# Whole rows and whole weights, and expert 1's weight loads behind two row gathers

## The diff under test

A row of y_rows now is five pieces of 128: 512 features whole, 16 floats of difference, and an unused end that is zeroed once. The features are stored in the piece order, by permuting the columns of w_out when it is split, so w1 of experts 1 to 7 is loaded whole and only expert 0's stays spread. The units fetch their differences by five small gathers of their own. Expert 1's weight parts 1, 2 and 3 are loaded only when the rows of tile 2 (part 1) and tile 3 (parts 2 and 3) have landed. VectorE copies the unit's first rows behind the loop over expert 0's tiles instead of before it, and TensorE runs three chunks of the last tile's second product ahead of the first unit's transposes. The row stores are one DMA for a tile instead of three.

```diff
-PIECE_W = P + 4
-ROW = QUAD * PIECE_W
+DIFF = 16
+ROW = (QUAD + 1) * P
...
                 if f == TB:
                     sp.wait_ge(zeroed, 4)
+                    unused = ybuf.rearrange("(n p) d -> p n d", p=P)[:, :, DM + DIFF:]
+                    sp.dma_start(unused, zero[:, DM + DIFF - ROW:].unsqueeze(1).to_broadcast([P, NB, ROW - DM - DIFF])
+                                 ).then_inc(out_zero, 16)
...
             for n in range(QUANTA):
-                load_part(0, n)
+                if n < 2:
+                    load_spread(n)
+                else:
+                    load_part(0, n)
             store_diff(LAST - 1)
             store_y(LAST)
-            def load_weights(e):
-                for n in range(QUANTA):
-                    sp.wait_ge(w_lo, QUANTA * (e - 1) + n + 1)
-                    if n < 2:
-                        load_spread(e, n, n, raw_in[n])
-                    else:
-                        load_part(e, n)
-            load_weights(1)
-            store_diff(LAST)
+            for n in range(QUANTA):
+                if n == 2:
+                    store_diff(LAST)
+                sp.wait_ge(w_lo, n + 1)
+                if n > 0:
+                    sp.wait_ge(x_in, 16 * min(n + 2, 4))
+                load_part(1, n)
             for e in range(2, E):
                 for n in range(QUANTA):
...
-                    if n < 2:
-                        load_spread(e, n, n, uraw_in[n])
-                        continue
...
             pe.wait_ge(x_lo, last + 2)
+            second_product(last, range(0, 3))
             first_unit_x((0, 1))
-            second_product(last, range(0, 4))
+            second_product(last, range(3, 6))
             first_unit_x((2,))
-            second_product(last, range(4, FC2))
+            second_product(last, range(6, FC2))
...
-                round_ring(of_w_out(f), wout[0][:, f, :])
+                round_ring(of_w_out(f), by_piece(wout[0][:, f, :]), by_chunk)
...
+            def unit_exps(u):
+                act.wait_ge(u_din, 16 * UB * u + 16 * UB)
+                nc.scalar.activation(u_w[:, bass.ds(UB * u, UB)], u_diff[:, :, 0], ACT.Exp).then_inc(u_wexp, 1)
...
             part(QUANTA + 3)
-            for j in gathered(0):
-                order_rows(j)
             dve.wait_ge(plan_done, PLANNED)
             last = last_tile(dve)
             with dve.Fori(EARLY, last + 1) as g:
                 low_x(g + 1)
                 finish(g - 1)
                 low_h(g)
+            for j in gathered(0):
+                order_rows(j)
             unit_low_x(0, 0)
...
-                        low_ring(of_w_out(f), wout[1][:, f, :], wout[0][:, f, :])
+                        low_ring(of_w_out(f), by_piece(wout[1][:, f, :]), by_piece(wout[0][:, f, :]), by_chunk)
...
             def unit_indices(piece, at_col, steps):
                 blocks = gathered(piece)
+                if piece == 1:
+                    nc.gpsimd.tensor_copy(idx_d, diff_idx[:, bass.ds(at_col - SLOTC, UB)])
...
+            def unit_diffs():
+                for j in range(UB):
+                    pool.sem_inc(dma_turn, 1)
+                    nc.gpsimd.indirect_dma_start(u_diff[:, j, :], None, ydiffs, bass.IndirectOffsetOnAxis(idx_d[:, j:j + 1], 0),
+                                                 bounds_check=most_diffs, oob_is_err=False).then_inc(u_din, 16)
...
                 for j in summed(0):
                     unit_sums(u, j + UB_A)
-                pool.wait_ge(u_read, UB * u + UB + UB_A)
+                pool.wait_ge(u_turned, UB * u + UB)
+                pool.wait_ge(u_wexp, u + 1)
                 unit_indices(1, next_col, steps + 3)
                 for j in gathered(1):
                     unit_pieces(j, idx_ub, j - UB_A)
+                unit_diffs()
                 for j in summed(1):
                     unit_scatter(u, j)
```

More of the change, by code:

```diff
@@ L67 @@
 WE = DC * F2 + FC2 * DM
-STORED = 16 * TB
 PLACE_BITS = WE.bit_length() - 1
@@ L217, in program @@
         assert 4 * FC2 * UA <= g2_at - x2_at and g2_at + 4 * FC2 * UA <= y_at + 4 * DM
-        u_row = at(raw_at + 4 * 2 * QW, "u_row", [P, UB_A, QUAD, PIECE_W])
+        u_whole = at(raw_at + 4 * 2 * QW, "u_whole", [P, UB_A, ROW])
+        u_row = at(raw_at + 4 * 2 * QW, "u_row", [P, UB_A, QUAD, P])
         u_x = [at(raw_at + 4 * (3 * QW + n * DC * UA), f"ux_{m}", [P, DC, UA], F32R) for n, m in enumerate(("hi", "lo"))]
@@ L255, in program @@
         topi = sb("topi", [P, TB, 8], U32)
-        diff = sb("diff", [P, TB, ROW - DM])
+        diff = sb("diff", [P, TB, DIFF])
         expert = sb("expert", [P, 2, TB])
@@ L273, in program @@
         e_div = sb("e_div", [P, 1])
-        u_w = sb("u_w", [P, UB * (UNITS_MAX + 1)])
-        u_div = sb("u_div", [P, UB_A])
+        after_gate = wgn[:].rearrange("p c e -> p (c e)")
+        u_w, after_gate = after_gate[:, 0:UB * (UNITS_MAX + 1)], after_gate[:, UB * (UNITS_MAX + 1):]
+        u_diff, after_gate = after_gate[:, 0:UB * DIFF].rearrange("p (j w) -> p j w", w=DIFF), after_gate[:, UB * DIFF:]
+        u_div, after_gate = after_gate[:, 0:UB], after_gate[:, UB:].bitcast(I32)
+        diff_idx, idx_d = after_gate[:, 0:UCOL], after_gate[:, UCOL:UCOL + UB]
         idx_ua = sb("idx_ua", [P, QUAD, UB_A], I32)
@@ L379, in program @@
         u_in = [sem(f"u_in{i}") for i in range(UB_A)]
-        u_tx = sem("u_tx"); u_ordered = sem("u_ordered"); u_xhi = sem("u_xhi"); u_xlo = sem("u_xlo"); u_read = sem("u_read")
+        u_tx = sem("u_tx"); u_ordered = sem("u_ordered"); u_xhi = sem("u_xhi"); u_xlo = sem("u_xlo"); u_din = sem("u_din"); u_wexp = sem("u_wexp")
         u_l1 = sem("u_l1"); u_hhi = sem("u_hhi"); u_hlo = sem("u_hlo"); u_l2 = sem("u_l2")
@@ L462, in inputs, with by_piece, by_chunk @@
             return [(j, slice(a, b), slice(block_at[j] + a, block_at[j] + b)) for j, a, b in parts]
+        def by_piece(row):
+            return row.rearrange("p (a c i) -> p a c i", a=QUAD, c=DC)
+        def by_chunk(row):
+            return row.rearrange("p (c a i) -> p a c i", a=QUAD, c=DC)
         def y_of_act(i):
@@ L468, in raw_loads @@
         def raw_loads(k, uses):
-            return 16 * min(uses, 1) + (16 * (QUAD if k < 2 else 1) if uses == 2 else 0)
+            return (16 * QUAD if k < 2 else 16) * min(uses, 1) + (16 if uses == 2 else 0)
         def uraw_loads(e, k):
-            return 16 * (QUAD + 1) * (e - 1) + 16 * (QUAD if k < 2 else QUAD + 1)
+            return 32 * (e - 1) + (16 if k < 2 else 32)
         def half_of(k, half):
@@ L482, in _ @@
         def _(sp):
-            sp.sem_inc(y_stored, STORED)
-            sp.sem_inc(d_stored, STORED)
+            sp.sem_inc(y_stored, 16)
+            sp.sem_inc(d_stored, 16)
             def load_v(b, g):
@@ L560, in _ @@
             for n, w in enumerate((w_gate, w_noise)):
-                sp.dma_start(wgn[:, :, n * E:(n + 1) * E], w.rearrange("(c p) e -> p c e", p=P)
-                             ).then_inc(wg_loaded, 16)
+                for c_ in range(DC):
+                    sp.dma_start(wgn[P // QUAD * c_:P // QUAD * (c_ + 1), :, n * E:(n + 1) * E],
+                                 w[P * c_:P * (c_ + 1), :].rearrange("(a i) e -> i a e", a=QUAD)).then_inc(wg_loaded, 16)
             for f in range(TB, FC):
@@ L576, in store_y, with load_spread @@
                 sp.wait_ge(y_act, i + 1 + more if more else i + 1)
[L577 to L580, removed]
+                rows = ybuf[bass.ds(i * TT, TT), :].rearrange("(b p) d -> p b d", p=P)
+                sp.dma_start(rows[:, :, 0:DM], y_sb[:]).then_inc(y_stored, 16)
             def store_diff(i):
                 sp.wait_ge(diff_done, i + 1)
[L584 to L589, removed]
+                rows = ybuf[bass.ds(i * TT, TT), :].rearrange("(b p) d -> p b d", p=P)
+                sp.dma_start(rows[:, :, DM:DM + DIFF], diff[:]).then_inc(d_stored, 16)
+            def load_spread(k):
                 for a in range(QUAD):
-                    src = spread_part(w1, e, k, a)
-                    dst = raw[P // QUAD * a:P // QUAD * (a + 1), at_part * QW:(at_part + 1) * QW]
-                    sp.dma_start(dst.rearrange("p (c f) -> p c f", c=src.shape[1]), src).then_inc(signal, 16)
+                    src = spread_part(w1, 0, k, a)
+                    dst = raw[P // QUAD * a:P // QUAD * (a + 1), k * QW:(k + 1) * QW]
+                    sp.dma_start(dst.rearrange("p (c f) -> p c f", c=src.shape[1]), src).then_inc(raw_in[k], 16)
             def load_part(e, k):
@@ L839, in transpose_x @@
                 for d in range(DC):
-                    x = nc.tensor.transpose(eX[:, d, :], rows[:, d * PIECE_W:d * PIECE_W + P], ident[:])
+                    x = nc.tensor.transpose(eX[:, d, :], rows[:, d * P:(d + 1) * P], ident[:])
                 x.then_inc(tx_done, 1)
@@ L936, in _ @@
                              skip_group_check=True).then_inc(tab_mm, 1)
-            pe.wait_ge(wg_loaded, 32)
+            pe.wait_ge(wg_loaded, 32 * DC)
```

(79 more changed lines are left out.)

## What the kernel has to compute

```python
attn = softmax(mask(q k^T / 8)) v          # 4 x 8 heads x 576 x 64; half the heads a window of 32,
                                           # half every 4th of 128 back
x = attn.transpose(0, 2, 1, 3).reshape(2304, 512)
h = x @ w_in                               # 512 x 2048
x = (h * cos(h)) @ w_out                   # 2048 x 512
noisy = x @ w_gate + log1p(exp(x @ w_noise)) * noise        # 8 experts
top2 and their softmax weights top2_w
for e in range(8):                         # out[rows of e] += weight * expert
    out[mask] += top2_w[mask, k, None] * (relu(x[mask] @ w1[e]) @ w2[e])   # 512 x 1024, 1024 x 512
```

## Where the time went without the edit

| | before |
|---|---|
| median of 3 runs (lowest to highest) | 1010.31 us (1009.04 to 1011.03) |
| the profiled execution: its time, its span | 1013.29 us, 1011.6 us |
| TensorE matmul busy | 985.6 us (97%) |
| VectorE, ScalarE, GpSimd busy | 599.3, 456.4, 478.8 us |
| granted TensorE clock in 40 slices | 0.9 or full, but 0.8 in two (50 to 75 us, about 607 to 632 us) |
| DMA packets | 118068, of which 82483 under 512 B |
| queue q1 (SyncE): packets, share of 16 engines' span | 101232, 26.2% |

### One profiled run, no edit

How to read it: one execution, slowest core, us unless ns; L and a number is a source line. 1 busy time by engine, 2 the same in 40 slices (tenths; PEclk the granted TensorE clock), 3 DMA queues, 4 the chain that set the end, 5 groups by cost and what they waited for, 6 DMA issues and landing times. The chain is left out here.

```text
span 1011.6 us, 17890 instructions
## 1 busy us (share of the span) xinstructions
PE 985.6 (97%) x6068; PEld 867.5 (86%) x6068; DVE 599.3 (59%) x1229; ACT 456.4 (45%) x1112; POOL 478.8 (47%) x442
## 2 busy tenths in 40 slices
PE   6989999999999999999999989999999999999997
PEld 5878899889889889889887778989898988989896
DVE  4868866666676586576676653555554553545432
ACT  5869755454454544634537421333333333313321
POOL 2646787222222222222231264766657565766665
PEclk9989999999999999999999998999999999999999
DMA  9876347100100101004207471464645455464222
GB/s 193 184 171 151 93 120 252 33 2 1 31 1 2 29 1 31 0 1 128 71 11 146 128 170 54 151 173 137 144 144 129 115 155 138 148 151 152 67 65 88
DMA packets 118068, 100.15 MB, mean 99 GB/s; under 512 B 82483, under 2 KB 92179, under 8 KB 118000
## 3 DMA queue, kind: packets, MB, share of 16 engines
q1 hardware_dynamic: 101232, 66.38, 26.2%
q0 software_dynamic: 11936, 31.70, 10.9%
q10 hardware_dynamic: 4832, 1.18, 0.6%
HBM read 81.15 MB, written 20.07 MB: 100 GB/s over the span
## 5 line engine op out<-in xcount | busy, mean ns | idle before, releaser
L1887 POOL TENSOR_TENSOR g_lo<-gate,g_hi 128x384 fp32r<-128x384 f32 x95 | 97.8, 1029 | 278.9 <-ACT g_hi L1144 278.9
L1213 ACT ACTIVATE uh_hi<-ps 128x306 fp32r<-128x306 f32 (+1 forms) x112 | 47.6, 425 | 235.0 <-PE ps L159 235.0
L158 PE MATMUL ps<-ux_lo,w_hi 128*128 128x306 f32 (+1 forms) x448 | 136.6, 305 | 0.0
L159 PE MATMUL ps<-ux_hi,w_hi 128*128 128x306 f32 (+1 forms) x448 | 136.0, 304 | 0.0
L157 PE MATMUL ps<-ux_hi,w_lo 128*128 128x306 f32 (+1 forms) x448 | 135.8, 303 | 0.0
L1612 DVE SCALAR_TENSOR_TENSOR uh_lo<-ps,uh_hi 128x306 fp32r<-128x306 f32 (+1 forms) x112 | 53.2, 475 | 137.1 <-ACT uh_hi L1213 137.1
L157 PE MATMUL ps<-x_hi,w_lo 128*128 128x384 f32 x384 | 133.6, 348 | 0.1
L159 PE MATMUL ps<-x_hi,w_hi 128*128 128x384 f32 x384 | 129.4, 337 | 0.0
L158 PE MATMUL ps<-x_lo,w_hi 128*128 128x384 f32 x384 | 129.3, 337 | 0.0
L157 PE MATMUL ps<-w_hi,g_lo 128*128 128x512 f32 x288 | 114.1, 396 | 0.5 <-DVE g_lo L1558 0.5
L159 PE MATMUL ps<-w_hi,g_hi 128*128 128x512 f32 x288 | 114.1, 396 | 0.0
(11 more groups left out here) (238 smaller groups left out, 2096.3 us busy)
## 6 DMA issues: line engine op xcount, KB each, us to landing
xT<-in_w SPq DMA_DIRECT2D x18, 1024.0 KB, 7.4
xT<-in_w SPq DMA_DIRECT2D x56, 256.0 KB, 5.0
out<-table SPq DMA_DIRECT2D x18, 256.0 KB, 3.9
y_rows<-y_sb SPq DMA_DIRECT2D x18, 256.0 KB, 4.8
y_sb<-in_w_out SPq DMA_DIRECT2D x16, 256.0 KB, 3.0
q_raw<-in_q SPq DMA_DIRECT2D x40, 96.0 KB, 3.2
k_raw<-in_k SPq DMA_DIRECT2D x30, 96.0 KB, 2.8
w_raw<-in_w_in SPq DMA_DIRECT2D x4, 512.0 KB, 6.1
```

Source lines behind the costliest of these rows:

```text
L158: nc.tensor.matmul(psum, s_hi, m_lo, start=False, stop=False)
L159: return nc.tensor.matmul(psum, s_hi, m_hi, start=False, stop=stop)
L1213: nc.scalar.activation(u_h[0][:, f, piece_at[piece]], psH[:, f % 2, 0:PIECE[piece]], ACT.Relu).then_inc(u_hhi, 1)
L1887: nc.gpsimd.tensor_tensor(g2[1][:, f % 2, :], gate[:, f % 2, :], g2[0][:, f % 2, :], ALU.subtract).then_inc(glo_done, 1)
```

## Timing with the edit

The edit cost 3.4% of the run time.

The changed kernel took 1042.67 us (median of 4 runs, 1042.0 to 1047.28) against 1009.67 us before (1007.33 to 1011.03): a ratio of 1.0339, 95% interval 1.0308 to 1.0369. The profiled execution after has a span of 1040.3 us, against 1011.6; the one before was long among its like (1013.29 us), so the two spans differ by 28.7 us where the medians differ by 33.0.

The account below looks back on a forecast made before the run. The prediction took GpSimd, issuing gathers and scatters one by one, to become the bound, with a turn of about 59.5 us: 1010.3 + 39 - 5 + 1.5 = 1045.8, say 1045 us, 8 times in 10 between 1028.0 and 1055.0.

Parts of the forecast that it names:

- GpSimd becomes the bound of the units, +39 us: Units of experts 1 to 7: five more gathers and an index copy, 6.7 us a turn against 2.4 slack; +39 us.
- Issue, not traffic: GpSimd's queue in the units: each added gather was priced at 1.3 us of issue, five plus index copy 6.7 us.
- The prediction's rival: Units: 64-byte gathers cost GpSimd far less, under 2.4 us slack a unit; 1004.3 us; faster by over 0.2% given 0.07.
- The last gathers lie behind the last matmul: Kernel end: the last five gathers sit between piece gathers and last scatters, behind the last matmul; +6.7 us even if nothing else is late.
- The passage from expert 0 to expert 1, -5 us: Ahead of the units: row-gather wait closes, -2 us; xe_lo wait shrinks, -1.5 us; clock falls less, -1.5 us.
- The second wait for a row gather: Ahead of the units: TensorE waited 4.1 us for row gathers twice; only the one under expert 1's weight loads should close.
- the 2.3 us wait behind the unit's rows: Ahead of the units: TensorE's wait for xe_lo, from VectorE standing at the unit's rows; moving those copies saves 1.5 us.
- the clock: Ahead of the units: the clock, 0.8 in a slice there, may fall less; -1.5 us.
- The start, +1.5 us: Kernel start: 2,304 more small packets ahead of the weight ring and GpSimd's strided reads; +1.5 us.

## Afterwards

### Why the prediction was right

The main cause: five difference gathers more in every unit (6.5 us of GpSimd, at 1.3 us each), on an engine that issues its gathers one after the other and waited for other engines only 2.4 us a unit. With these gathers left out and all else of the change kept, the kernel took 1002.32 us instead of 1042.67; the kernel before with only such five gathers added took 1043.01 us instead of 1009.69.

- **GpSimd becomes the bound of the units, +39 us.** Right. The prediction took a gather as 1.3 us of GpSimd's queue, counted eight sets of five with an index copy (53.6 us) and subtracted the 14.6 us in which GpSimd had waited for another engine. From the last scatter of expert 0 to the end the trace has 428.2 us after the change and 391.0 before: +37.2. A turn of GpSimd's loop, one unit, went from 55.18 to 58.91 us, and the wait for another engine went to nothing. The difference of 2 us lies in the waits for GpSimd's own scatters, which the sum had held fixed: 43.8 us (21.6 and 22.2) became 42.2 (19.3 and 22.9).
- **Issue, not traffic.** The sum priced a gather by its place in the queue whatever its size. Right: one gather of 320 bytes a row took 0.99 us of GpSimd, one of 64 bytes 1.00, and with one in place of five the kernel took 1005.64 us. The prediction's rival, that small gathers would cost GpSimd less, is ruled out. What stays open is whether the price goes by the instruction or by its 128 rows, and the 1.0 us of a gather is not fixed: the 18 that overlapped VectorE's writing of low parts took 1.8 to 2.9 us. The Trainium skill says of such an instruction (Perfetto Trace Analysis, section "DMA Instruction — SWDGE (GPSIMD)") that its end in the profile is when the descriptors have been written, not when the data has moved. The trace agrees that the two lie apart: 1.0 us of instruction for a difference gather, and 2.3 to 3.3 us from issue to landing.
- **The last gathers lie behind the last matmul.** Right: at the end they take 1027.55 to 1034.04 us, while the last result was ready at 1024.8. In the kernel without them the last scatter waits 1.5 us for that result.
- **The passage from expert 0 to expert 1, -5 us.** About right in size (from the row gather of expert 0's tile 1 to its last scatter 85.4 us before, 79.0 after: -6.4), wrong in one reason and made up of other parts, so the size is partly luck. The prediction counted 2 us for one of TensorE's two waits for a row gather, the one under expert 1's weight loads (at 556 to 558 us), which the change was to close by holding these loads back. The wait closed, but the holding was not needed for it: without the difference gathers and with the loads free again TensorE has no such wait either, and the kernel took 1000.08 us against 1002.32 with the loads held, intervals overlapping. Loading the weights whole instead of spread took part in it as far as the gather goes: with the loads whole and free it took 5.1 us to land at 413 GB/s, with expert 1's w1 spread again 8.1 us at 225 GB/s. But TensorE then waited only 0.4 us, and that single run was no slower (996.92 us), so most of the old wait stays unexplained. Holding back moved the collision to a scatter 15 us later, which took 7.6 us to land.
- **The other waits of the passage.** Too small. The second wait for a row gather, 2.0 us, which the prediction left standing, closed too, but a new one of 1.9 us for h_lo (ended at 579 us) took its place; the 2.3 us wait behind the unit's rows became one of 1.5 us for h_lo, -0.8 instead of -1.5; and the clock, granted at 0.90, 0.84 and 0.75 over 590 to 620 us before, was full there after the change and fell to 0.83 over 580 to 590 instead: as an estimate from these stretches 5.1 us of lost clock became 1.7, where 1.5 had been counted back.
- **The start, +1.5 us.** Not seen. While the first tile of the cosine layer ran (140 to 180 us), TensorE was idle for 0.8 us that it had not been idle before. The time from the start to the gather of tile 1 differs by 2.1 us the other way (535.3 us before, 533.1 after), but the granted clock had fallen to 0.66 over 60 to 70 us in the execution profiled before. The kernel before with five gathers added, which is the same up to there, had it full and came to that gather at 531.8: executions of the same code differ by more than the term.

### What to carry to other kernels

Before work goes to an engine that looks half idle, lay one turn of its loop out from the timeline: instructions, the gaps between them, waits for its own transfers, and what is left of waits for others; only the last is slack, here 2.4 us of 55. An indirect gather of 128 rows costs its issuing engine 1.3 us here whatever its bytes, so gather wider rather than more often: the floats that rode along in the old pieces cost no instruction of their own. When a transfer is held back to protect another, look at what it meets at its new time.

### What was not expected of the hardware

- Expert 1's w1, 2 MB, loaded as eight DMAs of 32 partitions, gave 267 and 225 GB/s in 538 to 546 us; as two DMAs of 128 partitions, with those of w2 behind them, 387 and 413 GB/s in the same stretch, with the DMA engines at a share of 1.0 either way. So the share alone does not show that a transfer is slow. The Trainium skill's rule of 128 partitions and at least 1 MiB a DMA for bandwidth (DMA: Bandwidth & Descriptors, section Rules for kernel authors) points the same way, and these runs agree with it; they change partitions and size of a DMA together.
- A wait of TensorE of 2 us was not followed by the same clock each time: after the one at 556 to 558 us in the kernel before, the granted clock stayed full (1.00 over 558 to 562), after the one that ended at 579 us in the kernel after it was 0.83 over the next 10 us, a mix of the two levels (2.4 and 1.2 GHz): from 580 us on matmuls that had taken 0.40 us took 0.63.
- The gathers of GpSimd that took 1.8 us and more instead of 1.0 (21 before, 18 after) all overlap VectorE's writing of low weight parts, two arrays of 128x2048 in and one out.
